# Gated linear attention and two feed-forward layers on one core: reordering the first two units

**Profile.** The page is one execution under the profiler, slowest core; times in us unless marked ns, Lnnn a source line. Parts: engine busy times, 40 slices in busy tenths (PEclk is TensorE's granted clock), DMA queues, the critical chain, the costliest instruction groups (busy, mean ns, idle before and its releaser), DMA issues.

```text
span 1075.8 us, 24199 instructions
## 1 busy us (share of the span) xinstructions
PE 966.2 (90%) x9864; PEld 938.5 (87%) x9864; DVE 630.5 (59%) x1231; ACT 419.3 (39%) x801; POOL 261.4 (24%) x312
## 2 busy tenths in 40 slices
PE   0268488898899989999999999999999999999998
PEld 0267488888889989899899999999999999999998
DVE  7677579586685895867855467534434343434343
ACT  0124334344345444454454545333333333333332
POOL 4343355251241432514210133210101010101000
PEclk9999679899999999999999999999999999999999
DMA  9732852743636245363432224000000000000000
GB/s 218 174 84 71 170 111 87 127 90 75 107 98 136 52 116 110 61 160 59 120 51 57 61 61 125 7 1 23 23 1 23 2 23 1 23 1 23 1 23 23
DMA packets 169518, 74.62 MB, mean 69 GB/s; under 512 B 133376, under 2 KB 159680, under 8 KB 169408
## 3 DMA queue, kind: packets, MB, share of 16 engines
q1 hardware_dynamic: 147104, 51.67, 21.0%
q10 hardware_dynamic: 22304, 21.41, 9.2%
HBM read 51.12 MB, written 20.74 MB: 67 GB/s over the span
## 4 chain that ended last, share of the span: by engine, by line
PE 73%; DVE 12%; issue 7%; ACTq 2%; POOL 2%; ACT 2%; DMA 2%; SPq 0%; DVEq 0%; POOLq 0%
PE acc_ps L647 11%; PE h_ps L647 11%; PE h_ps L648 11%; PE h_ps L649 11%; PE acc_ps L649 11%; PE acc_ps L648 11%; DVE prod L904 3%; PE at_ps L563 2%; PE at_ps L608 2%; DVE sS L908 2%; PE at_ps L546 1%; PE at_ps L597 1%; DVE St L1000 1%; PE at_ps L575 1%; ACTq L329 1%
## 5 line engine op out<-in xcount | busy, mean ns | idle before, releaser
L1050 DVE SCALAR_TENSOR_TENSOR h_ps<-g,h_ps 128x384 f32<-128x384 f32 x256 | 143.6, 561 | 271.7 <-ACT g L815 169.0
L719 ACT ACTIVATE g_hi<-h_ps 128x384 fp32r<-128x384 f32 x256 | 125.9, 492 | 151.7 <-DVE h_ps L1050 151.3
L647 PE MATMUL h_ps<-x_hi,wa_hi 128*128 128x384 f32 x384 | 135.4, 353 | 28.4 <-DVE g_lo L1056 27.8
L815 ACT ACTIVATE g<-h_ps,half_bias 128x384 f32<-128x384 f32 x128 | 74.5, 582 | 179.4 <-PE h_ps L649 179.4
L647 PE MATMUL acc_ps<-g_hi,wb_hi 128*128 128x384 f32 x384 | 138.0, 359 | 5.0 <-issue 2.4
L810 ACT ACTIVATE g<-h_ps,half_bias 128x384 f32<-128x384 f32 x128 | 74.5, 582 | 172.7 <-PE h_ps L649 151.1
L648 PE MATMUL h_ps<-x_lo,wa_hi 128*128 128x384 f32 x384 | 132.4, 345 | 0.0
L649 PE MATMUL h_ps<-x_hi,wa_lo 128*128 128x384 f32 x384 | 132.1, 344 | 0.0
L649 PE MATMUL acc_ps<-g_hi,wb_lo 128*128 128x384 f32 x384 | 131.1, 341 | 0.7 <-issue 0.7
L648 PE MATMUL acc_ps<-g_lo,wb_hi 128*128 128x384 f32 x384 | 131.2, 342 | 0.0
L647 PE MATMUL acc_ps<-wa_hi,g_hi 128*128 128x384 f32 x384 | 128.8, 335 | 0.0
(11 more groups left out here) (165 smaller groups left out, 1711.0 us busy)
## 6 DMA issues: line engine op xcount, KB each, us to landing
pT<-d_p SPq DMA_DIRECT2D x30, 168.0 KB, 2.9
x_mid<-in_q ACTq DMA_DIRECT2D x32, 144.0 KB, 4.5
tm<-d_q SPq DMA_DIRECT2D x58, 72.0 KB, 2.4
tm<-d_k SPq DMA_DIRECT2D x58, 72.0 KB, 2.6
x_mid<-in_k ACTq DMA_DIRECT2D x28, 144.0 KB, 5.0
kS<-d_e SPq DMA_DIRECT2D x56, 72.0 KB, 2.6
vv<-in_v SPq DMA_DIRECT2D x56, 72.0 KB, 3.1
ba<-in_alpha ACTq DMA_DIRECT2D x26, 144.0 KB, 3.8
```

The source lines that it names most:

```text
L647: nc.tensor.matmul(out_ap, hi_l, hi_r, start=start, stop=False, skip_group_check=True)
L719: return nc.scalar.activation(dst, src, ACT.Copy, **kw)
L815: nc.scalar.activation(g[:, s % 2, :], h_ps[:, s % 2, 0:U], ACT.Relu, bias=half_bias[:, 1:2], scale=1.0).then_inc(s_sq, 1)
L1050: nc.vector.scalar_tensor_tensor(full, g[:, s % 2, :], ops[0], full, ops[1], ops[2]).then_inc(s_g, 1)
```

**Starting point.**

- median of 3 runs: 1078.59 us (1077.0 to 1078.62)
- profiled execution's own time: 1077.65 us
- span of its profile: 1075.8 us
- busy: TensorE matmuls, VectorE, ScalarE, GpSimd: 90%, 59%, 39%, 24%
- TensorE busy of 20 us, 80 to 100 us: 17.97, granted clock 1.00
- 100 to 120 us: 11.67, clock 0.79
- 120 to 140 us: 11.39, clock 0.59
- 140 to 160 us: 17.55, clock 0.86
- TensorE busy of the last 516 us: 511.64, clock 1.00

**Reference program.**

```python
for t in range(S):
    state = alpha[:, :, t, :, None] * state + np.einsum('bhd,bhe->bhde', k[:, :, t], v[:, :, t])
    y[:, :, t] = np.einsum('bhd,bhde->bhe', q[:, :, t], state)
...
x = np.ascontiguousarray(attn_out.transpose(0, 2, 1, 3)).reshape(B * S, H * D)
# first layer: h = x @ w_in; g = h if h >= 1, 0 if h <= -1, else (h + 1) ** 2 / 4; x = g @ w_out
# second layer: h = x @ w_in; g = h * clip(h + 3, 0, 6) / 6; out = g @ w_out
```

**Patch.** The values of a unit's first pair are issued on SyncE ahead of its sums. The low halves of weight groups 2 to 7 go from GpSimd to VectorE, behind a slot's attention and ahead of its `g_low`; group 2 moves into slot 0. The transfers of unit 0's rows and keys go from ScalarE's queue to SyncE's. Row 0 of unit 1 goes behind the first pair's `keep`, the later rows move by the same step, and rows 4 to 7 go ahead of the slots; GpSimd's `from_chunk` goes ahead of the decays. In the tables unit 1's pairs come one slot earlier, its rows earlier, and unit 2's rows from row 4 on one slot later; the raw loads for units 2 and 3 shift by at most one slot.

```diff
@@ -46,9 +46,9 @@
 
 def rows_table():
 
-    at = {0: [(1, 4), (1, 5)], 1: [(1, 6), (1, 7)], 2: [(1, "ends"), (1, 8)], 3: [(1, 9), (1, "keys")], 4: [(1, 10)],
-          5: [(1, 11)], 6: [(2, 0), (2, 1)], 7: [(2, 2)], 8: [(2, 3)], 9: [(2, 4), (2, 5)], 10: [(2, 6), (2, 7)],
-          11: [(2, "ends"), (2, 8)], 12: [(2, 9)], 13: [(2, "keys"), (2, 10)], 14: [(2, 11)]}
+    at = {0: [(1, "ends"), (1, 8)], 1: [(1, 9), (1, "keys")], 2: [(1, 10)], 3: [(1, 11)], 6: [(2, 0), (2, 1)],
+          7: [(2, 2)], 8: [(2, 3)], 10: [(2, 4), (2, 5)], 11: [(2, 6), (2, 7)], 12: [(2, "ends"), (2, 8)], 13: [(2, 9)],
+          14: [(2, "keys"), (2, 10)], 15: [(2, 11)]}
     for b in range(3, UNITS):
         first = blocks_from(b)
         for after, what in ((0, (0, 1)), (2, (2,)), (3, (3,)), (5, (4, 5, 6, 7)), (6, ("ends", 8)), (8, (9,)),
@@ -64,7 +64,7 @@
 
 def raw_table():
 
-    at = {2: [(2, "a")], 3: [(2, "k")], 4: [(2, "q")], 14: [(3, "a")], 15: [(3, "q")], 16: [(3, "k")]}
+    at = {1: [(2, "a")], 2: [(2, "k")], 4: [(2, "q")], 14: [(3, "a")], 16: [(3, "q")], 17: [(3, "k")]}
     for b in range(4, UNITS):
         first = blocks_from(b - 1)
         for after, what in ((11, "a"), (12, "q"), (13, "k")):
@@ -75,7 +75,7 @@
 def pair_slots(a):
 
     if a == 1:
-        return (5, 7, 9, 11), (6, 8, 10, 12), 13
+        return (4, 6, 8, 10), (5, 7, 9, 11), 12
     if a == 2:
         return (17, 20, 23, 26), (18, 21, 24, 27), 28
     first = FS * (a - 1)
@@ -248,16 +248,16 @@
         A_AT = {s: PAIRS * a + k for a in range(1, UNITS) for k, s in enumerate(pair_slots(a)[0])}
         B_AT = {s: PAIRS * a + k for a in range(1, UNITS) for k, s in enumerate(pair_slots(a)[1])}
         V_AT = {pair_slots(a)[2]: a for a in range(1, UNITS)}
-        DT_AT = {FS * (b - 2) + (13 if b > 2 else 15) if b > 1 else 4: b for b in range(1, UNITS)}
+        DT_AT = {FS * (b - 2) + (13 if b > 2 else 15) if b > 1 else 3: b for b in range(1, UNITS)}
         TAB_AT = {s + (1 if b > 2 else 0): b for s, b in DT_AT.items()}
         X_AT = {}
         for a in range(1, UNITS):
             for c, s in enumerate((pair_slots(a)[1][2], pair_slots(a)[1][3], pair_slots(a)[2])):
                 X_AT[s + 1] = (a, c)
 
-        W_LOAD = {1: 4, 3: 5, 5: 6, 7: 7}
+        W_LOAD = {1: 4, 2: 5, 5: 6, 7: 7}
         W_HIGH = {0: 3, 3: 4, 5: 5, 7: 6, 9: 7}
-        W_LOW = {1: 3, 4: 4, 6: 5, 8: 6, 10: 7}
+        W_LOW = {0: 2, 1: 3, 4: 4, 6: 5, 8: 6, 10: 7}
 
 
         def tm_here(eng, n):
@@ -456,8 +456,8 @@
                 write_e(b)
                 load_tm(n)
                 load_kS(n)
+                load_v(n)
                 write_S(b)
-                load_v(n)
                 load_S(n)
                 load_v(n + 1)
                 load_S(n + 1)
@@ -505,10 +505,17 @@
             sp.wait_ge(s_qo, outs(0))
             sp.wait_ge(s_ko, outs(0))
             rows_in(sp, 0, first_tm[0])
+            sp.wait_ge(s_eo, 32)
+            keys_in(sp, 0, first_kS[0])
+            rows_in(sp, 1, first_tm[1])
+            keys_in(sp, 1, first_kS[1])
             sp.wait_ge(s_red, ROWS)
             sp.wait_ge(s_dzero, 16 * PAIRS)
             sums_out(sp, 0)
             rows_in(sp, 2, first_tm[2])
+            keys_in(sp, 2, first_kS[2])
+            rows_in(sp, 3, first_tm[3])
+            keys_in(sp, 3, first_kS[3])
             sp.wait_ge(s_So, 128)
             for n in range(2):
                 sp.dma_start(pT[0:R, n], d_p[:, ORDER[n]]).then_inc(first_S[n], 16)
@@ -836,24 +843,15 @@
             block_decays(0)
             w_high(0)
             w_high(1)
-            act.wait_ge(s_eo, 32)
-            keys_in(act, 0, first_kS[0])
-            act.wait_ge(s_qo, outs(0))
-            act.wait_ge(s_ko, outs(0))
-            rows_in(act, 1, first_tm[1])
-            keys_in(act, 1, first_kS[1])
             act.wait_ge(s_red, ROWS)
             act.wait_ge(s_dzero, 16 * PAIRS)
             sums_out(act, 1)
             dims(0)
-            rows_in(act, 3, first_tm[3])
-            keys_in(act, 2, first_kS[2])
-            keys_in(act, 3, first_kS[3])
             dims(1)
             load_w(act, 2)
-            load_w(act, 3)
             pair_out(0)
             dims(2)
+            load_w(act, 3)
             dims(3)
             pair_out(1)
             pair_out(2)
@@ -1119,33 +1117,40 @@
             block_ends(0)
             for i in range(2 * SUB, ROWS):
                 row(0, i)
-            row(1, 0)
             w_low(0)
             levels(0)
             w_low(1)
             states(0)
             levels(1)
-            row(1, 1)
             keep(0)
+            row(1, 0)
             states(1)
             keep(1)
             levels(2)
-            row(1, 2)
+            row(1, 1)
             states(2)
             keep(2)
             levels(3)
-            first_low(0)
-            row(1, 3)
+            row(1, 2)
             states(3)
             keep(3)
+            first_low(0)
             first_low(1)
+            row(1, 3)
             first_low(2)
-            for i in range(LAG):
-                join(i)
-                g_low(i)
+            row(1, 4)
+            row(1, 5)
+            join(0)
+            g_low(0)
+            row(1, 6)
+            join(1)
+            g_low(1)
+            row(1, 7)
             for s in range(L2):
                 join(s + LAG)
                 attention(s)
+                if s in W_LOW:
+                    w_low(W_LOW[s])
                 g_low(s + LAG)
                 if s % FS == FS - 1:
                     finish(s // FS)
@@ -1287,12 +1292,6 @@
                 pool.wait_ge(s_mhi, (u - UNITS) * KM + c + 1)
                 x_low(u, c, x_mid[:, u - UNITS, c, :])
 
-            def w_low(j):
-                hi, lo, src = group_parts(j)
-                pool.wait_ge(s_whi, j + 1)
-                pool.wait_ge(s_w, j)
-                nc.gpsimd.tensor_tensor(lo, src, hi.bitcast(F32), ALU.subtract).then_inc(s_w, 1)
-
             def swap_high(j):
                 hi, _, src = swap_parts(j)
                 s = (UNITS - 1) * FS + j // 2
@@ -1317,8 +1316,6 @@
             def slot(s):
                 if s in B_AT:
                     from_chunk(B_AT[s])
-                if s in W_LOW:
-                    w_low(W_LOW[s])
                 for b, what in ROWS_AT.get(s, ()):
                     behind(b, what)
                 if s in X_AT:
@@ -1349,15 +1346,15 @@
             third_keys(0)
             first_ends()
             tables(0)
+            from_chunk(0)
             behind(1, 0)
-            from_chunk(0)
+            from_chunk(1)
             behind(1, 1)
-            from_chunk(1)
+            from_chunk(2)
+            from_chunk(3)
             behind(1, 2)
-            from_chunk(2)
             behind(1, 3)
-            from_chunk(3)
-            w_low(2)
+            behind(1, 7)
             for s in range(L2):
                 slot(s)
             swap_high(2 * FS - 1)
```

**Estimate beforehand.** TensorE was taken to wait for rows and sums through VectorE and the transfer queues. 7 + (20 - 6 - 6) - 3 = 12, and a little more from SyncE's values later, gave 14 us: 1064.5 us, between 1056 and 1074.

**Effect.** The edit hardly moved the run time (+0.34%).

The changed kernel took 1082.03 us (median of 6 runs, 1081.08 to 1082.91) against 1078.18 us (6 runs) for the kernel before on the same chip: a ratio of 1.0034, 95% interval 1.0019 to 1.005. It is slower by about 4 us; 14 us less were forecast, and the time lies outside the range.

What follows compares the result with a forecast made beforehand.

Steps and rivals of the forecast that it cites:

- The front: Before the first gate: about 2 us for the first pair plus about 5 us behind it, so gates start near 78 us.
- GpSimd's multiply and the fourth state: Before the gates: the last pair's output stood behind the multiply at 78.46 us; multiply and state come first, worth about 5 us.
- the credit of 2 us for that pair: Before the gates: VectorE's 8.37 us wait goes, the first pair waits for its sums instead; about 2 us gained, not 8.
- the 78 us forecast: Start of the gates, claimed near 78 us after the gains of about 2 and about 5 us ahead of them.
- The slots: In the gates: unit 1's first pair some 20 us earlier, less about 6 repeating the front and about 6 lost.
- both waits of the first pair: In the gates, unit 1: rows landing only at 120.24 us and products standing 8.33 us; both go, some 20 us earlier.
- That exchange: In the gates: about 6 us lost because one slot fewer of gated work lies ahead of unit 1's first pair.
- The values ahead of the sums: In the gates: values issued first remove the 8.33 us stand of unit 1's first products; part of some 20 us.
- The low halves on VectorE: Six low halves moved from GpSimd, 1.75 us each, 10.5 us in all; a third, about 3 us, counted as cost.
- The prediction's own way to a slower kernel: Early gates: VectorE holds every one and sums still arrive late; 10.5 us paid in full, about 1083 us; chance of slower 0.08.
- its condition that sums arrive late: Part of the slower case, about 1083 us: the sums still arrive late while VectorE holds every early gate.

**Why the prediction was wrong.**

**The main cause.** Small transfers that an engine waits for were made to leave together with bulk loads that nobody needs yet, and landed late. Before the gates the load of the first pair's sums left at 52.19 us, 2.6 us behind weight group 2's load (768 KB, 49.62 us), and took 8.56 us to land; in the kernel before it left at 47.68 us, ahead of that load (55.59 us), and took 2.4. In the first slots the rows of unit 1 left at 106.7 to 109.1 us, in the midst of unit 2's raw alphas and keys (1,152 KB) and weight groups 4 and 5, which left between 102 and 110.5 us; they took 11.4 us to land instead of 2.6. Between 84 and 150 us TensorE's waits for rows grew from 1.5 to 16.4 us, which took back the 8.3 us of waiting for values and the 4.2 us of waiting for VectorE that the change did save. With unit 2's raw loads issued before the slots and unit 0's transfers put back on ScalarE, the rest of the change as it was, the kernel took 0.9914 of the time before (0.9887 to 0.994) instead of 1.0034 (1.0019 to 1.005); with either alone 0.9999 and 0.9993. So with both collisions repaired the change gains about 9 us instead of losing about 4. The early raw loads were not tried in the kernel before, where TensorE waited only 1.5 us for those rows.

**The front: 7 us forecast, nothing measured.** The prediction credited 2 us where VectorE no longer stands 8.37 us for the sums of unit 0, and 5 us where GpSimd's multiply and the fourth state come earlier. The first gate ran at 85.93 us against 86.05. What comes behind the first pair was quicker, by 3.2 us of the 5 forecast: from its scores to the first gate it is 25.1 us (60.85 to 85.93) and was 28.3 us (57.78 to 86.05). But the first pair's sums made the scores wait 11.00 us, until 60.85 us, 3.1 us later than before. The step that failed is the credit of 2 us for that pair: the sixteen added issues were seen, but not that they put the sums behind a weight load, 8.56 us from issue to landing instead of 2.4. Two things brought this about. The sums left 4.5 us later, and the weight load 6 us earlier, since VectorE, which no longer stood 8.37 us, let ScalarE go on sooner (it copied the first pair's keys at 41.99 us instead of 50.18); fewer issues on ScalarE did little, for with the transfers back there the load still left at 50.29 us, but then behind the sums (48.03 us). With that load alone put behind the first pair's output the sums landed in 3.5 us and the first gate ran at 81.28 us; with the transfers back on ScalarE at 79.01 us, close to the 78 us forecast.

**The slots: 8 us forecast net, a loss measured.** The prediction took the rows of unit 1 and the values some 20 us earlier. The issue of the rows did come 9.2 us earlier, and yet TensorE used them at 121.05 us against 120.28 us before, since they took 11.4 us to land against 2.6. The failing step is that a transfer's landing time was taken as fixed while its start was moved; the raw loads and group 5, which stayed within a microsecond of where they were and in the kernel before had been issued 5 us or more ahead of the rows, now ran beside them. With the raw loads of unit 2 issued before the slots the rows were used at 115.0 us, and with the transfers back on ScalarE as well at 109.3 us. The second step that failed is that both waits of the first pair would simply go: in the changed kernel TensorE stood another 7.96 us at 141.22 us for the second pair's rows, for which it had not waited before. SyncE issued them at 129.94 us, behind the loads of the first pair's sums, and they took up to 9.0 us to land beside weight group 6's load (129.85 us). This wait stayed between 7.3 and 8.6 us in every kernel traced with the values ahead; no run set out to remove it, and it may be part of why the repaired kernel won 9 us and not 14. And the pairs of unit 1 had been moved one slot earlier, so the same wait at the same time stood with one slot less done: before, gate 7 had started at 120.09 us when the rows came; after, gate 6 at 114.11 us was the last ahead of them and gate 7 started at 128.08. That exchange, a slot's work for an earlier pair, was in the sum at 6 us; it was paid, and what it should buy did not come. Neither putting the pairs back by a slot nor loading weight group 5 a slot later again was tried.

**The values ahead of the sums: right, but worth half.** Issuing the values of a unit's first pair ahead of its sums was to remove the 8.33 us wait of unit 1's first products. It did, in the whole change and alone. As the only edit to the kernel before it gives 0.9961 (0.9944 to 0.9977) of the time, about 4 us less; the rest passes on to the scores, which then stand 5.20 us for their sums, and to TensorE, which stands 7.73 us for the second pair's rows.

**The low halves on VectorE: wrong sign.** They were put down as a cost of 3 us, at 1.75 us each; VectorE took 1.75 to 2.95 us for each. With the low halves back on GpSimd the changed kernel took 1.0085 (1.0047 to 1.0124) of the time before instead of 1.0034: by the medians the move is worth about half a per cent, the intervals overlapping at their edges. On GpSimd each took 3.4 to 4.6 us; where one met a row of VectorE's, the row took 3.85 us instead of 0.92, and TensorE's wait for `g_lo` behind it was 7.68 us instead of 4.12. Not all six met a row, so this explains the sign and not the size. The prediction's own way to a slower kernel, VectorE full of low halves and holding every early gate, named a time near the measured one (1083 us), but by the wrong mechanism: TensorE's waits for VectorE's `g_lo` between 84 and 150 us fell from 8.9 to 4.7 us, and taking the low halves off VectorE made nothing faster. Only its condition that sums arrive late came true.

**What to carry to other kernels.**

When an engine is freed earlier, look at what it issues next: a prefetch (a load for later use) that comes forward can land in front of the one small transfer that the critical engine waits for, whichever queue each is on. Add up the bytes in flight around the moved transfer before its old landing time is used in a sum. Put bulk loads where the DMA engines are idle (here 60 to 100 us at a share under 0.2), and test reorderings in parts: one line of this change won 4 us, and the whole lost as much.

**What the runs showed of the hardware.**

A load of 72 KB whose landing took 2.6 us in one kernel took 11.4 us in the other with the DMA engines 0.92 busy, and the issue of eight small transfers on SyncE took 9.02 us instead of 5.75. A row of VectorE that took 0.92 us alone took 3.85 us beside a low half of 3.44 us on GpSimd. In the kernel with both repairs TensorE's granted clock was 0.97 instead of 0.76 from 100 to 120 us, but 0.78 instead of 1.00 from 80 to 100 us; over the five stretches from 80 to 180 us the mean was 0.88 against 0.84. How much of the gain is the clock and how much the waits the runs do not part.
